# The first batch's probability-times-v products: each head in its own 64 columns of the TensorE array

**Profile.** One profiled execution on the slowest core, in us unless ns is written; L12 is line 12 of the kernel. 1 busy time (PEld: TensorE's weight loads), 2 busy tenths in 40 slices (PEclk: granted clock), 3 DMA queues, 4 the chain that ended last, 5 costly groups with the idle time before them and its releaser, 6 DMA issues.

```text
span 1186.7 us, 16923 instructions
## 1 busy us (share of the span) xinstructions
PE 1170.4 (99%) x5763; PEld 1058.3 (89%) x5763; DVE 758.7 (64%) x1354; ACT 643.3 (54%) x1179; POOL 718.5 (61%) x598
## 2 busy tenths in 40 slices
PE   7999999999999999999999999999999999999998
PEld 5769999899999989998999999999999998988898
DVE  8951148887774277876666787884123276779972
ACT  8941146567551366656655476664333445667641
POOL 7978967889954336663645756634589668660000
PEclk9999999999999999999999999999999999999999
DMA  4569996777655778888768788877665561324543
GB/s 159 159 234 316 317 310 218 267 236 238 221 201 196 248 231 252 258 251 255 238 233 273 250 243 261 257 232 205 227 213 209 213 224 67 120 73 149 180 130 115
DMA packets 127863, 257.50 MB, mean 217 GB/s; under 512 B 49824, under 2 KB 59808, under 8 KB 127776
## 3 DMA queue, kind: packets, MB, share of 16 engines
q1 hardware_dynamic: 124176, 250.89, 65.3%
q10 hardware_dynamic: 3600, 5.51, 1.3%
HBM read 187.99 MB, written 52.69 MB: 203 GB/s over the span
## 4 chain that ended last, share of the span: by engine, by line
PE 80%; DVE 8%; ACT 5%; issue 2%; POOL 2%; SPq 1%; DMA 1%; ACTq 0%
PE acc L1268 20%; PE acc L1267 20%; PE acc L1269 20%; PE s_ps L1164 3%; PE s_ps L1165 3%; PE acc L1219 2%; PE acc L1418 2%; PE acc L1420 2%; PE acc L1419 2%; DVE scratch L2344 2%; PE t_ps L1239 2%; ACT scratch L1831 2%; ACT scratch L1829 1%; DVE t_ps L2342 1%; PE t_ps L1241 1%
## 5 line engine op out<-in xcount | busy, mean ns | idle before, releaser
L908 POOL TENSOR_TENSOR w_lo<-w_lo_whole,w_hi 128x768 fp32r<-128x768 f32 (+1 forms) x100 | 195.0, 1954 | 31.1 <-ACT w_hi L1675 25.7
L1267 PE MATMUL acc<-x_hi,w_hi 128*128 128x448 f32 x576 | 211.3, 367 | 0.0
L1268 PE MATMUL acc<-x_lo,w_hi 128*128 128x448 f32 x576 | 210.9, 366 | 0.0
L1269 PE MATMUL acc<-x_hi,w_lo 128*128 128x448 f32 x576 | 210.8, 366 | 0.0
L1267 PE MATMUL acc<-h_hi,w_hi 128*128 128x448 f32 x480 | 176.9, 369 | 0.0
L1268 PE MATMUL acc<-h_lo,w_hi 128*128 128x448 f32 x480 | 175.5, 366 | 0.0
L1269 PE MATMUL acc<-h_hi,w_lo 128*128 128x448 f32 x480 | 175.3, 365 | 0.0
L908 POOL TENSOR_TENSOR pt_lo<-pt_lo_whole,pt_hi 128x1344 fp32r<-128x1344 f32 x24 | 74.7, 3114 | 127.6 <-ACT pt_hi L1591 127.6
L1267 PEld LDWEIGHTS acc<-x_hi,w_hi 128*128 128x128 f32 x576 | 108.2, 188 | 9.6 <-issue 0.2
L1268 PEld LDWEIGHTS acc<-x_lo,w_hi 128*128 128x128 f32 x576 | 108.2, 188 | 9.6 <-issue 0.2
L1269 PEld LDWEIGHTS acc<-x_hi,w_lo 128*128 128x128 f32 x576 | 108.2, 188 | 9.3
(11 more groups left out here) (310 smaller groups left out, 2849.9 us busy)
## 6 DMA issues: line engine op xcount, KB each, us to landing
w_lo<-w_pair SPq DMA_DIRECT2D x96, 384.0 KB, 4.0
w_lo_whole<-w SPq DMA_DIRECT2D x88, 384.0 KB, 3.9
w_hi<-w_pair SPq DMA_DIRECT2D x72, 384.0 KB, 4.4
w_pair<-w_lo SPq DMA_DIRECT2D x52, 384.0 KB, 4.6
qk_in_whole<-qk SPq DMA_DIRECT2D x37, 512.0 KB, 6.5
w_pair<-w_hi SPq DMA_DIRECT2D x36, 384.0 KB, 5.1
w_lo<-w_pair SPq DMA_DIRECT2D x21, 512.0 KB, 4.8
w_hi_whole<-w SPq DMA_DIRECT2D x21, 512.0 KB, 4.0
```

Of the source, the lines that this page charges most:

```text
L908: return e.tensor_tensor(out, whole, f32(hi), ALU.subtract)
L1267: e.matmul(out[:, 0:S], w_hi[u % HI][:, wb, :], a_hi[:, kb, :], start=first, stop=False)
L1268: e.matmul(out[:, 0:S], w_hi[u % HI][:, wb, :], a_lo[:, kb, :], start=False, stop=False)
L1269: return e.matmul(out[:, 0:S], w_lo[u % LO][:, wb, :], a_hi[:, kb, :], start=False, stop=last)
```

**Old kernel.**

- time before, median of 3: 1185.39 us (1184.91 to 1188.91)
- the profiled execution: its own time, its span: 1188.53 us, 1186.7 us
- TensorE busy over the span: 1170.4 us (99%)
- VectorE, ScalarE, GpSimd busy: 758.7 (64%), 643.3 (54%), 718.5 us (61%)
- chain that ended last, by engine: PE 80%, DVE 8%, ACT 5%
- first product of the weights begins at: 82.2 us

**Reference program.**

```python
scores = scale * np.matmul(q, k.transpose(0, 1, 3, 2))
scores = cap * np.tanh(scores / cap)
attn = softmax(scores)                      # exp(scores - max) / (sum + 1e-9)
x = np.matmul(attn, v)                      # (4, 12, 448, 64) -> (1792, 768)
x = (1 / (1 + np.exp(-(x @ w_gate))) * (x @ w_val)) @ w_out     # d_ff 1536
h = x @ w_in                                # d_ff 2048
y = (h * np.cos(h)) @ w_out2
```

**Change tried.** The two heads' products use only 64 columns of the array each: head 0 writes partitions 0 to 63 of the output bank, head 1 partitions 64 to 127, and the matmuls of the two heads alternate. The zero halves of v go away in chunks 0 to 2; the shared last chunk stays a 128-column matmul. One buffer holds the v of both heads, and two buffers alternate for even and odd pairs. All products of a pair now stand in the third and fourth of its four steps, none in the first two.

```diff
-            def load_v_alone(pr, d):
-                if pr > 0:
-                    e.wait_ge(s_pv, 2 * (pr - 1) + d + 1)
-                at = slice(0, CH + d)
-                e.dma_start(v_whole[d][:, at, :, :], v0[2 * pr + d, :, at, :, :]).then_inc(s_v0ld[d], 16)
+            def load_v_alone(pr):
+                if pr > 1:
+                    e.wait_ge(s_pv, 2 * (pr - 1))
+                e.dma_start(v_whole[pr % 2][:, :, :, :], v0[pr, :, :, :, :]).then_inc(s_v0ld[pr % 2], 16)
...
-            def times_v_alone(pr, d, half):
+            def times_v_alone(pr, half):
+                out = o_alone(pr)
                 if half == 0:
-                    for x in (TILES * pr + t for t in ((2, 3) if d == 0 else (4, 6))):
-                        e.wait_ge(*copied(x))
-                    e.wait_ge(s_v0ld[d], 16 * (pr + 1))
-                    if d == 0:
-                        e.wait_ge(*normalised(min(TILES * (pr + 1), ALONE * TILES - 1)))
-                    if d == 0 and pr >= 2:
+                    for t in (2, 3, 4, 6):
+                        e.wait_ge(*copied(TILES * pr + t))
+                    e.wait_ge(s_v0ld[pr % 2], 16 * (pr // 2 + 1))
+                    e.wait_ge(*normalised(min(TILES * (pr + 1), ALONE * TILES - 1)))
+                    if pr >= 2:
                         e.wait_ge(s_x, pr - 1)
-                for c in (0, 1) if half == 0 else (2, 3) if d == 1 else (2,):
-                    m = e.matmul(o_alone(pr)[:, 0:S], v_whole[d][:, c, :, :].rearrange("p a d -> p (a d)"),
-                                 pt_alone[pr % 2][:, c, d * S:(d + 1) * S], start=(d == 0 and c == 0), stop=(c == CH))
+                for c in (0, 1) if half == 0 else (2,):
+                    for d in range(2):
+                        m = e.matmul(out[D * d:D * (d + 1), 0:S], v_whole[pr % 2][:, c, d, :],
+                                     pt_alone[pr % 2][:, c, d * S:(d + 1) * S], start=(c == 0), stop=False, skip_group_check=True)
+                        if c == 2 and d == 0:
+                            m.then_inc(s_pv, 1)
                 if half == 1:
-                    m.then_inc(s_pv, 1)
+                    e.matmul(out[:, 0:S], v_whole[pr % 2][:, CH, :, :].rearrange("p a d -> p (a d)"),
+                             pt_alone[pr % 2][:, CH, S:2 * S], start=False, stop=True, skip_group_check=True).then_inc(s_pv, 1)
...
                 i, r = divmod(m - NG - 2, NG)
-                if 0 <= i < PAIRS:
-                    times_v_alone(i, r // 2, r % 2)
+                if 0 <= i < PAIRS and r >= 2:
+                    times_v_alone(i, r - 2)
```

More of the change, by code:

```diff
@@ L839, in _ @@
                     e.wait_ge(s_second_ld, 16)
-            for d in range(2):
-                load_v_alone(0, d)
+            load_v_alone(0)
             for pr in range(PAIRS):
                 load_qk(pr + 2, 0)
-                if pr > 1:
-                    load_v_alone(pr - 1, 1)
+                if pr > 0:
+                    load_v_alone(pr)
                 load_qk(pr + 2, 1)
-                if pr > 0:
-                    load_v_alone(pr, 0)
                 for n in ((), (), (0,), (1,), (2, 3), (4, 5))[pr]:
                     load_whole(*halves[n])
-            load_v_alone(PAIRS - 1, 1)
             for b in range(B):
@@ L2534 @@
     v_pairs = v_heads[:H].reshape(PAIRS, 2, S, D)
-    v0 = np.zeros((PAIRS, 2, P, CH + 1, 2, D), np.float32)
+    v0 = np.zeros((PAIRS, P, CH + 1, 2, D), np.float32)
     for d in range(2):
-        v0[:, d, :, :CH, d, :] = v_pairs[:, d, :LAST].reshape(PAIRS, CH, P, D).transpose(0, 2, 1, 3)
-        v0[:, 1, D * d:D * (d + 1), CH, d, :] = v_pairs[:, d, LAST:]
+        v0[:, :, :CH, d, :] = v_pairs[:, d, :LAST].reshape(PAIRS, CH, P, D).transpose(0, 2, 1, 3)
+        v0[:, D * d:D * (d + 1), CH, d, :] = v_pairs[:, d, LAST:]
     arrays = {
         "qk": np.concatenate([qk, caps], axis=2),
-        "v0": v0.reshape(H, P, CH + 1, 2, D),
+        "v0": v0,
         "v": np.concatenate([chunks(v_heads[H:EARLY * 2]), chunks_by_quarter(v_heads[EARLY * 2:EARLY * 2 + 2]),
```

**Outcome.** The edit hardly moved the run time (+0.19%).

| | before | after |
|---|---|---|
| median | 1186.36 us (22 runs) | 1188.42 us (22 runs) |
| ratio | | 1.0019, 95% interval 1.0012 to 1.0026 |
| profiled execution, span | 1186.7 us | 1188.1 us |
| TensorE busy | 1170.4 us | 1163.7 us |
| first product of the weights begins | 82.2 us | 85.0 us |

The change makes the kernel slower by 0.2%, although TensorE is busy for 6.7 us less.

A forecast was written before the change was run, and what follows sets the result against it. The prediction took TensorE's chain in the alone stage as the bound, then VectorE's 10.56 us a pair: 1.8 us over about four periods plus 2.25 us for the last pair, about 4 us won, so 1181 us, range 1177 to 1188.

The forecast's parts named there:

- the overlap: Alone stage, products with v: matmuls in different column halves stream together, saving 2.25 us a pair; chance 2 in 3.
- The step that failed: Alone stage: TensorE needs 9.0 us, VectorE's 10.56 sets the period; at most 0.69 us a pair, 1.8 in all.
- The last pair's 2.25 us: End of the alone stage: nothing else hides the last pair's 5.27 us of products, so 2.25 us is won in full.
- The rival that the prediction named: Alone stage: no overlap (one in three), TensorE waits in two emptied steps; half a microsecond a pair, about 1189 us.

**Why the prediction was wrong.**

The prediction was 1181 us, some 4 us less than before; the kernel took 1188.42 us, 2 us more than before. In short: the overlap came, a loop of waits between TensorE and VectorE kept the period of a pair where it was, and two falls of TensorE's clock behind new holes in its work made the loss.

**That the halves of the array overlap was right.** The prediction gave it a chance of two in three, and hoped for 2.25 us a pair, so that TensorE would need 9.0 us a pair. In the changed kernel a pair's products take 3.5 us instead of 5.25, 1.75 less. TensorE is busy for 10.0 us of a period: besides that half microsecond, three transposes behind the 64-column products take 0.48 us instead of 0.33, and six behind TensorE's wait 0.87 instead of 0.66. With the heads one after the other, in the same columns, steps and buffers, they took 5.75 us, and the kernel 1200.1 us. The Trainium skill, "TensorE: Matmul & The Clock Gate", Part 3 on packing small matmuls, says that matmuls in distinct column groups run at once; this trace agrees: four matmuls in 1.66 us against three in 2.40 us.

**The step that failed is the period.** The prediction said: with overlap VectorE's 10.56 us sets it, so up to 0.69 us a pair is won, 0.45 after some waiting (1.8 us over four periods). It is 11.22 us after against 11.25 before: nothing. The sum took two loads, TensorE's and VectorE's, and the larger one as the limit. (A pair's scores are transposed in seven tiles, each copied out of PSUM before the products can use it.) But the two engines also wait for each other, in a loop: VectorE copies the seventh transposed tile out of PSUM, which lets TensorE transpose again; TensorE works for 7.9 us until the sixth tile is transposed; VectorE then needs 3.3 us to the end of the next copy of a seventh tile. Together 11.2. Before the change TensorE's part of it took 7.45 us, so the loop came to 10.7 (an estimate from these two numbers) and lay hidden under TensorE's own 11.25; that the two periods are so nearly equal is chance. Of a pair's four steps, the products once took 3.0 us in the two of the loop's TensorE part and 2.25 us in the other two. The change moved them all into the two steps inside, where they are 3.5 us, and emptied the two outside, where TensorE now waits 1.21 us a pair. So the saving was made outside of the loop, and inside there is half a microsecond more. Two runs show the loop: with the heads one after the other the products were 2.25 us longer and the period 2.25 us longer, 13.47, with VectorE idle for 2.7 us of it; and when, in a kernel whose clock was kept up by fillers (see below), only the shared product (0.95 us) was put behind the sixth tile's transposes instead of ahead of them, VectorE's 0.52 us of waiting went away, the period fell to 10.9 us and the kernel took 1185.27 us, 2.04 less, at equal work.

**The last pair's 2.25 us were not won either.** The prediction had them won in full, since nothing hides the last pair's products. They did shrink from 5.27 to 3.43 us, 1.84 less. But the first head's used to run while the last tile was still being copied; now all of them wait for that copy. With the clock kept up they ended at 82.24 us, as before the change (82.2): they began 1.9 us later. The prediction took the shorter product and left out that it starts later.

**The loss came by the clock; this is the main cause of the kernel being slower.** No term of the prediction had it. With the products gone from the first two steps, TensorE has holes in its work, two of 1.2 us up to 25.9 us and one of 2.0 us up to 72.3 us; after them the granted clock was 0.66 over 25 to 30 us and 0.57 over 73 to 77 us, that is partly at 1.2 GHz instead of 2.4, where it was 1.00 before the change. In that trace the first fall cost 1.5 us (from the transposes at 25.88 us to the products 3.6 us, 2.1 in a later pair), the second 1.6 (eight records 2.80 us instead of 1.65, the transposes behind them 1.39 instead of the 0.92 of an earlier pair). With small filler matmuls in those holes the clock stayed at 1.00, the stage ended 2.7 us earlier and the kernel took 1187.31 us, a ratio of 1.0002 (0.9991 to 1.0013) to before, in place of 1.0019 (1.0012 to 1.0026). So the clock is most of the loss, and all of it as far as the intervals can tell; the medians leave 0.55 us that no run explains. The loop is why there is no gain. That a hole alone brings the low clock is not shown: with the heads one after the other there were holes of 1.0, 1.2 and 2.0 us in the same three places, and the clock stayed at 1.00 behind them.

**The rival that the prediction named was half right.** It saw TensorE waiting in the two emptied steps, but only if the halves did not overlap, and put the price at half a microsecond a pair. The waiting came with the overlap; its price was not in the pairs but in the clock, and that the kernel ended near the 1189 us that the rival gave is luck. The case it described, products in two steps without overlap, took 1200.1 us, 13 us more than before by the medians, not 3 to 4. The 1189 us also lay outside the prediction's own range, to 1188 us, although it held the lack of overlap possible at one in three.

The stage ends 2.77 us later in the profile after, the whole run 1.4 us later, and 2.1 by the medians. Between 400 and 600 us TensorE waits 1.2 us for GpSimd's weights before the change and 0.4 after, which accounts for 0.8 of the 1.4 us given back; the rest was not traced.

**What to carry to other kernels.**

Where two engines are each busy for over 90% of a period, don't take the larger load for the limit: walk the loop of waits between them, and ask whether the work that goes away stands between two of its waits. Once the loop sets the period, work that moves into it costs in full and work that leaves the slack outside wins nothing. A product whose result is not awaited yet can go behind the transposes that somebody waits for (2.04 us here), but not so late that its own reader waits: one step later cost 4 us against the changed kernel by the medians. And on TensorE, a saving that turns into holes is to be checked against the granted clock of the stretch that follows.

**What the runs showed of the hardware.**

Two f32 matmuls of 448 columns in different 64-column halves of the array, both writing one PSUM bank, took 0.90 us together where 0.75 is one, four took 1.66; the heads one after the other gained nothing from having 64 columns each (0.75 us a matmul and 0.15 to begin). The clock fell after holes that look harmless, but not after all of them. In the changed kernel's trace it fell after two of 1.2 us that ended at 23.3 and 25.9 us, and after one of 2.0 us that ended at 72.3 us; the single ones of 1.21 us in the periods between were not followed by a fall. With the shared product a step later, holes of 1.94 us at 50.2 and 1.95 us at 63.5 us were followed by one, an equal hole at 38.5 us was not. With the heads one after the other neither holes of 1.21 us nor one of 2.03 us were. What decides it stays open.
